# Second batch's value sums on four column strips, an early U3 copy and a later first late tile in a fused attention and two-layer network kernel

### Which function is being tuned?

```python
k_sum = k.reshape(B, H, nb, 32, D).max(axis=3)
v_sum = v.reshape(B, H, nb, 32, D).mean(axis=3)
scores_l = where(|i - j| < 16, scale * q @ k.T, -1e9)
scores_s = scale * q @ k_sum.T + log(32)
a = exp(scores_all - max); a = a / (sum(a) + 1e-9)
x = a @ concat([v, v_sum])               # (1536 tokens, 512)
x = (silu(x @ w_gate) * (x @ w_val)) @ w_out
h = x @ w_in                             # (1536, 2048)
out = where(h >= 1, h, where(h <= -1, 0, (h + 1)**2 / 4)) @ w_out2
```

### Which lines change?

- Second batch's value sums: six matmuls of 128 output rows by 512 columns, in four places between products, become twelve of 32 rows by 256 columns in one place ahead of p1(0). Four consecutive ones write four strips of 32 rows of one bank, two for the blocks of each half of the tokens (early, late) times two for the halves of the columns. The values of the tokens are loaded in other pairs to match. ScalarE copies the result (256 columns) at once, and the transfers into `v_a` are four on the queue of SyncE, no longer two on ScalarE's.
- Denominators: the addition of 1e-9 is now a reduction over `total` and a constant second column.
- The last two output pairs of the first batch are copied by ScalarE, no longer by VectorE.
- In the first phase U3 (the sum behind p7) is copied behind the exponentials of its own unit and ahead of the silu, no longer at the start of the next unit.
- Tile 12's transposes come behind p7(1), and its values (with the scores of tile 14) behind p2(2).
- The first batch's value sums stand one tile earlier.

```diff
@@ -34,6 +34,7 @@
 VCH = S // P
 RING = 4
 SEL0 = WIN + (VCH - 1) * (P // BLOCK)
+VHALF = NB // 2
 MASKS = 3
 SELECTS = 5
 
@@ -71,7 +72,7 @@
 SLOTS_T = 9
 
 VALUES_AT = {7: (0, 1), 8: (2, 3), 9: (4, 5), 11: (6, 7)}
-SUMS_WITH = {3: (0, 1), 4: (2, 3), 5: (4, 5)}
+SUMS_WITH = {2: (0, 1), 3: (2, 3), 4: (4, 5)}
 SUMS_AT = ((2, 4), (4, 8), (8, TILES))
 
 
@@ -151,7 +152,8 @@
         q_a = at("q_a", 177152, [4, PAIRS, QT])
         q_d = at("q_d", 75776, [4, PAIRS, QT])
         k_a = at("k_a", 185344, [4, COLS // SUB, PAIRS, SUB])
-        v_sum = at("v_sum", 193536, [B, DM])
+        v_sum = at("v_sum", 193536, [DM])
+        v_part = at("v_part", 195584, [DM // 2])
         masked = at("masked", 197632, [2, PAIRS, COLS])
         sel = at("sel", 201728, [SEL0 - WIN + P])
         rel = at("rel", 203776, [2, S])
@@ -160,10 +162,10 @@
         ident = at("ident", 210944, [P])
         k_sum = at("k_sum", 211456, [B, 2, PAIRS, SUB])
         neg_max = at("neg_max", 212480, [RING, PAIRS])
-        total = at("total", 212544, [RING, PAIRS])
-        denom = at("denom", 212608, [RING, PAIRS])
-        inv = at("inv", 212672, [RING, PAIRS])
-        half = at("half", 212736, [1])
+        total = at("total", 212544, [RING, PAIRS, 2])
+        denom = at("denom", 212672, [RING, PAIRS])
+        inv = at("inv", 212736, [RING, PAIRS])
+        half = at("half", 212800, [1])
 
         ps = ctx.enter_context(nc.psum_tensor("ps", [P, 8, 512], F32))
         bank = [ps[:, i] for i in range(8)]
@@ -253,7 +255,7 @@
         v_pair_sums = sem("v_pair_sums")
         v_first_sums = [sem(f"v_first_sums{j}") for j in range(len(SUMS_AT))]
         v_late_loaded = [sem(f"v_late_loaded{j}") for j in range(2)]
-        v_late_sums = [sem(f"v_late_sums{j}") for j in range(2)]
+        v_late_sums = sem("v_late_sums")
         scores_done = sem("scores_done")
         masked_ready = sem("masked_ready")
         exp_done = sem("exp_done")
@@ -264,6 +266,7 @@
         prob_t_ready = sem("prob_t_ready")
         attn_done = sem("attn_done")
         first_out = sem("first_out")
+        last_out = sem("last_out")
         late_out = sem("late_out")
 
         t_ready = sem("t_ready")
@@ -372,8 +375,9 @@
 
             def load_v_tok(b):
                 src = v_rows[b, WINDOW:WINDOW + S, :].rearrange("(c p) d -> p c d", p=P)
-                for c in range(0, VCH, 2):
-                    sp.dma_start((v_tok_a, v_tok_b)[b][:, c:c + 2], src[:, c:c + 2]).then_inc(v_tok_loaded[b][c // 2], 16)
+                for c in range(VCH // 2):
+                    pair = slice(c, VCH, VCH // 2) if b else slice(2 * c, 2 * c + 2)
+                    sp.dma_start((v_tok_a, v_tok_b)[b][:, pair], src[:, pair]).then_inc(v_tok_loaded[b][c], 16)
 
             def load_q(pr):
                 q, c0 = q_first(pr)
@@ -384,8 +388,19 @@
                 if j == 0:
                     sp.wait_ge(v_sum_ready, 1)
                 c0, c1 = SUMS_AT[j]
-                sp.dma_start(v_s[WIN:, c0:c1], v_sum[WIN:, 0].unsqueeze(1).to_broadcast([P - WIN, c1 - c0, DM])
+                sp.dma_start(v_s[WIN:, c0:c1], v_sum[WIN:].unsqueeze(1).to_broadcast([P - WIN, c1 - c0, DM])
                              ).then_inc(v_first_sums[j], 16)
+
+
+            def place_late_sums():
+                sp.wait_ge(v_sum_ready, 2)
+                sp.wait_ge(trans_done, LAST_A)
+                for j in range(4):
+                    late, y = divmod(j, 2)
+                    n = P - WIN - VHALF if late else VHALF
+                    row = WIN + late * VHALF
+                    part_of = v_part[BLOCK * j:BLOCK * j + n].unsqueeze(1).to_broadcast([n, 4, DM // 2])
+                    sp.dma_start(v_a[row:row + n, :, y * (DM // 2):(y + 1) * (DM // 2)], part_of).then_inc(v_late_sums, 16)
 
             def load_qk(pr):
                 t0 = 2 * pr - TILES
@@ -476,6 +491,7 @@
             load_late(6)
             load_w(3)
             load_late(7)
+            place_late_sums()
             load_w(4)
             load_w(5)
             load_late(8)
@@ -506,18 +522,28 @@
 
         @block.tensor
         def _(pe):
-            def value_sums(b, i):
+            def first_value_sums(i):
                 if i == 0:
                     pe.wait_ge(sel_ready, 1)
-                    if b:
-                        pe.wait_ge(masked_ready, LAST_A - 1)
                 if i % 2 == 0:
-                    pe.wait_ge(v_tok_loaded[b][i // 2], 16)
+                    pe.wait_ge(v_tok_loaded[0][i // 2], 16)
                 c0 = SEL0 - WIN - i * (P // BLOCK)
-                last = nc.tensor.matmul(v_sum_ps[b][:], sel[:, c0:c0 + P], (v_tok_a, v_tok_b)[b][:, i],
-                                        start=i == 0, stop=i == VCH - 1)
+                last = nc.tensor.matmul(v_sum_ps[0][:], sel[:, c0:c0 + P], v_tok_a[:, i], start=i == 0, stop=i == VCH - 1)
                 if i == VCH - 1:
                     last.then_inc(v_sum_done, 1)
+
+
+            def late_value_sums():
+                pe.wait_ge(masked_ready, LAST_A - 1)
+                for i in range(VCH // 2):
+                    pe.wait_ge(v_tok_loaded[1][i], 16)
+                    c0 = SEL0 - i * (P // BLOCK)
+                    for j in range(4):
+                        late, y = divmod(j, 2)
+                        last = nc.tensor.matmul(v_sum_ps[1][BLOCK * j:BLOCK * j + BLOCK, 0:DM // 2], sel[:, c0:c0 + BLOCK],
+                                                v_tok_b[:, late * (VCH // 2) + i, y * (DM // 2):(y + 1) * (DM // 2)],
+                                                start=i == 0, stop=i == VCH // 2 - 1)
+                last.then_inc(v_sum_done, 1)
 
             def first_scores(s):
                 dst = score_banks(s)
@@ -568,8 +594,8 @@
                     for j, (c0, _) in enumerate(SUMS_AT):
                         if s == c0:
                             pe.wait_ge(v_first_sums[j], 16)
-                    if pr in (FIRST, FIRST + 1):
-                        pe.wait_ge(v_late_sums[pr % 2], 16)
+                    if pr == FIRST:
+                        pe.wait_ge(v_late_sums, 64)
                 pe.wait_ge(prob_t_ready, s + 1)
                 for x in range(2):
                     for half, row in ((0, 0), (1, 1), (1, 0), (0, 1)):
@@ -634,7 +660,7 @@
                 elif k:
                     pe.wait_ge(*evacuated(k - 1, (2, 5)[r]))
                 else:
-                    pe.wait_ge(first_out, FIRST - 1 + r)
+                    pe.wait_ge(last_out, r + 1)
                 product(v_ps(u), u, W_S1, X_T1, True)
 
             def p7(u):
@@ -763,7 +789,7 @@
                 for i in now[1:]:
                     first_values(i)
                 for i in SUMS_WITH.get(s, ()):
-                    value_sums(0, i)
+                    first_value_sums(i)
             first_transposes(LAST_A - 3)
             first_values(8)
             first_transposes(LAST_A - 2)
@@ -771,12 +797,9 @@
             first_transposes(LAST_A - 1)
             first_values(10)
             first_values(11)
-            value_sums(1, 0)
-            value_sums(1, 1)
+            late_value_sums()
             p1(0)
             p2(0)
-            value_sums(1, 2)
-            value_sums(1, 3)
 
             for k in range(PHASES):
                 u1 = PH_U0[k] + PH_LEN[k] - 1
@@ -786,11 +809,13 @@
                     if u >= 2:
                         p1(u)
                         p2(u)
+                    if late and r == 2:
+                        values(LAST_A, tile_out(AT1))
+                        late_scores(LAST_A + 2)
                     if r:
                         p4(u - 1)
                     p6(u)
                     if late and r == 0:
-                        value_sums(1, 4)
                         p1(1)
                         p2(1)
                     if r:
@@ -798,14 +823,13 @@
                     if late and r >= 2:
                         late_transposes(LAST_A + r - 1)
                     p5(u)
-                    if late and r == 0:
-                        value_sums(1, 5)
                     if late and r == 1:
-                        late_transposes(LAST_A)
                         late_scores(LAST_A + 1)
                     p7(u)
                     if late and r == 0:
                         late_scores(LAST_A)
+                    elif late and r == 1:
+                        late_transposes(LAST_A)
                     elif late:
                         values(LAST_A + r - 1, tile_out(AT1))
                         if u < u1:
@@ -830,15 +854,15 @@
 
         @block.scalar
         def _(act):
-            def copy_v_sum(b):
-                act.wait_ge(v_sum_done, b + 1)
-                nc.scalar.activation(v_sum[WIN:, b], v_sum_ps[b][WIN:, :], ACT.Copy).then_inc(v_sum_ready, 1)
-
-            def place_late_sums(j):
-                act.wait_ge(v_sum_ready, 2)
-                act.wait_ge(trans_done, LAST_A)
```

(39 more changed lines are left out.)

### What does the profiler show before the change?

How to read it: one execution, slowest core, us unless ns; L and a number is a source line. 1 busy time by engine, 2 the same in 40 slices (tenths; PEclk the granted TensorE clock), 3 DMA queues, 4 the chain that set the end, 5 groups by cost and what they waited for, 6 DMA issues and landing times.

```text
span 607.6 us, 10568 instructions
## 1 busy us (share of the span) xinstructions
PE 586.6 (97%) x3912; PEld 541.0 (89%) x3912; DVE 468.9 (77%) x906; ACT 362.5 (60%) x733; POOL 86.3 (14%) x80
## 2 busy tenths in 40 slices
PE   3989899999999999999999999999999999999997
PEld 3667789989899999999999999998878899998886
DVE  5589789888685768877776767998998479979833
ACT  4685887797754455666634545665655356655522
POOL 3660223433310002223210000000000000000000
PEclk9999999999999999999999999999999999999999
DMA  9894533433122112223212112321211323002112
GB/s 330 209 334 140 147 110 100 139 119 110 53 53 70 53 35 70 71 69 122 87 53 70 53 34 70 123 86 39 68 52 53 139 70 122 2 35 71 69 53 104
DMA packets 31330, 57.50 MB, mean 95 GB/s; under 512 B 3184, under 2 KB 5744, under 8 KB 31280
## 3 DMA queue, kind: packets, MB, share of 16 engines
q1 hardware_dynamic: 31120, 56.57, 28.8%
q10 hardware_dynamic: 160, 0.26, 0.2%
HBM read 52.23 MB, written 3.15 MB: 91 GB/s over the span
## 4 chain that ended last, share of the span: by engine, by line
PE 77%; DVE 9%; ACT 8%; issue 3%; DMA 1%; POOL 0%; ACTq 0%; POOLq 0%; SPq 0%; DVEq 0%
PE ps L589 41%; PE ps L735 18%; PE ps L701 15%; ACT prob L852 2%; ACT prob_s L852 1%; ACT L957 1%; DVE hid_lo L1242 1%; PE ps L517 1%; PE ps L557 1%; DMA k_raw<-k_t_dram 1%; DVE rel L1248 1%; DVE h L1251 1%; DVE x_lo L1174 1%; DVE masked L1128 1%; DVE t_late L1166 1%
## 5 line engine op out<-in xcount | busy, mean ns | idle before, releaser
L589 PE MATMUL ps<-x_hi,w_hi 128*128 128x384 f32 x560 | 191.1, 341 | 2.8 <-ACT part L942 1.5
L589 PE MATMUL ps<-x_lo,w_hi 128*128 128x384 f32 x560 | 187.4, 335 | 0.0
L589 PE MATMUL ps<-x_hi,w_lo 128*128 128x384 f32 x560 | 187.3, 334 | 0.0
L589 PEld LDWEIGHTS ps<-x_hi,w_hi 128*128 128x128 f32 x560 | 105.1, 188 | 9.5 <-issue 5.2
L589 PEld LDWEIGHTS ps<-x_hi,w_lo 128*128 128x128 f32 x560 | 105.2, 188 | 0.6 <-issue 0.5
L589 PEld LDWEIGHTS ps<-x_lo,w_hi 128*128 128x128 f32 x560 | 105.1, 188 | 0.0
L971 ACT ACTIVATE wout_hi<-wout_raw 128x512 fp32r<-128x512 f32 x56 | 35.3, 631 | 95.1 <-PE ps L735 52.0
L735 PE MATMUL ps<-wout_hi,hid_hi 128*128 128x512 f32 x192 | 74.8, 390 | 0.8 <-DVE wout_lo L1236 0.8
L735 PE MATMUL ps<-wout_hi,hid_lo 128*128 128x512 f32 x192 | 75.2, 392 | 0.1
L735 PE MATMUL ps<-wout_lo,hid_hi 128*128 128x512 f32 x192 | 74.8, 389 | 0.0
L1236 DVE TENSOR_TENSOR wout_lo<-wout_raw,wout_hi 128x512 fp32r<-128x512 f32 x56 | 38.6, 689 | 40.0 <-ACT wout_hi L971 39.6
(11 more groups left out here) (121 smaller groups left out, 929.3 us busy)
## 6 DMA issues: line engine op xcount, KB each, us to landing
w_raw<-w_dram SPq DMA_DIRECT2D x80, 256.0 KB, 2.9
wout_raw<-w_dram SPq DMA_DIRECT2D x56, 256.0 KB, 2.6
out_dram<-y_out SPq DMA_DIRECT2D x12, 256.0 KB, 2.1
v_s<-v_rows_dram SPq DMA_DIRECT2D x6, 384.0 KB, 12.2
v_a<-v_rows_dram SPq DMA_DIRECT2D x6, 384.0 KB, 3.4
v_tok_a<-v_rows_dram SPq DMA_DIRECT2D x3, 512.0 KB, 8.0
k_raw_b<-k_t_dram SPq DMA_DIRECT2D x3, 512.0 KB, 7.6
v_tok_b<-v_rows_dram SPq DMA_DIRECT2D x3, 512.0 KB, 10.0
```

The source lines that it names most:

```text
L589: last = nc.tensor.matmul(dst, lhs, rhs, start=start and kk == 0 and i == 0, stop=kk == 1 and i == 2, skip_group_check=not start)
```

### How fast was the old version?

| | |
|---|---|
| median of three (lowest, highest) | 608.24 us (607.99, 608.75) |
| the profiled execution: time, span | 609.53 us, 607.6 us |
| TensorE busy (PE) | 586.6 us, 97% |
| VectorE, ScalarE, GpSimd busy | 468.9, 362.5, 86.3 us |
| granted TensorE clock | 1.0 throughout |
| TensorE busy in 40 to 50, 50 to 60, 60 to 70 us | 8.84, 9.37, 8.65 us |
| VectorE busy in the same stretches | 9.16, 9.66, 6.55 us |
| TensorE's waits in 158 to 172 us | 0.30, 0.87 and 0.18 us; from 72 to 158 us it is busy 98% or more |
| starts of the matmuls inside one product | 0.17 us apart |
| additions for the denominators (x24) | 6.5 us, 0.16 to 0.88 us each |
| VectorE's copies of the first batch's last two output pairs | 0.68 us each, at 42.96 and 46.87 us |

### Faster or slower?

Change in run time: -0.42%.

The new kernel takes 606.46 us (median of 22 executions, 603.6 to 609.27), the kernel before 608.79 us (22 executions beside them). The ratio is 0.9958, 95% interval 0.9944 to 0.9972: 2.6 us or 0.42% less.

A forecast was written before the change was run, and what follows sets the result against it. The prediction took TensorE, busy 97% of the span, as the bound, so gains must come from its idle or replaced time. Terms 0.5 + 2.4 = 2.9 us gave 605.3 us, range 603.8 to 607.4.

The forecast's parts named there:

- the shorter value sums are off the path: Second batch's value sums: TensorE work falls from about 5 to 1.4 us, most of the saving becoming idle time before the third product.
- 0.5 us from VectorE's relief: Up to 58.55 us: two 0.68 us copies leave VectorE and short reduces replace additions, moving the third product; 0.5 us gained.
- 2.4 us between 58 and 71 us: From 58.55 to 70.80 us: 2.4 us of TensorE waits go, 0.98 us for late tile's probabilities, most of the rest U3.
- a gain behind 72 us: Beyond 72 us: TensorE has almost no waits, so the earlier gain is kept; no further gain was counted.
- The strongest counter-case: Early U3 copy makes ScalarE wait ahead of its silu; ten units lose 0.3 us each, about 609.5 us; slower given 0.06.

### Why was the prediction right, and what it left out?

**The measured gain of 2.6 us is the early U3 copy.** With that copy alone in the kernel before, the ratio of times to the kernel before was 0.9959 (2.5 us less); with everything but it in the new kernel, 0.9998; with the whole change, 0.9958. U3 is the sum behind the product p7, and the next unit's p4 needs its copy. In every second unit before, ScalarE did the copy behind a table load of 1.28 us and a silu of 0.53 us. Moved ahead of both, it takes the period of two units from 18.75 to 18.35 us, and the stretch from tile 13's to tile 22's transposes from 84.76 to 82.64 us. The rest of the change gained in some places and lost in others, and its sum is about nothing.

**Right: the shorter value sums are off the path.** The prediction said that four strips at once cut about 5 us of TensorE work to 1.4 us and that most of it turns into idle time, since the third product waits for VectorE. The instructions start within 1.43 us, and waits of 1.51 and 1.40 us for the low parts of X opened behind them. With the old sums back in the new kernel the ratio was 0.9959 against 0.9958.

**Right in size: 0.5 us from VectorE's relief.** The prediction gave it to two copies that leave VectorE and to short reduces in place of additions. The third product came from 50.11 to 49.59 us and p4 of unit 0 from 58.55 to 58.04 us in the profiled executions. The reduces have no share in it: with the additions back in the new kernel the third product starts 5.32 us behind the start of the sums, with the reduces 5.31 us, in the kernel before 5.82 us. That leaves the copies, which were not put back alone.

**Mis-sized: 2.4 us between 58 and 71 us.** The prediction took 2.4 us of waits to go there, 0.98 us of them for the late tile's probabilities and most of the rest for U3. By tile 13's transposes 1.55 us had been gained since the start, so 1.04 us here. The 0.98 us wait for the late tile's probabilities did go, but with that tile back in its old place only 0.44 us were lost up to tile 13. The early U3 also gave only 0.44 us here (without it p4 of unit 0 and tile 13 stood at 58.19 and 73.07 us, with it at 58.04 and 72.48 us): p4 of unit 1 could start sooner, and then p6 waited for the copy of p1, which still stood behind the table load. The only listed wait for U3 behind p4 of unit 0 was 0.17 us, at 70.80 us. The prediction took all waits of the stretch as removable and did not ask which copy would be late next.

**Missed: a gain behind 72 us.** The prediction held that TensorE has almost no waits there and that the gain is only kept. The idle of 0.17 us in every second unit was read as nothing; its unit was 0.41 us longer than its neighbour, since the idle is listed against modelled ends of matmuls, while the starts lie 0.42 us further apart than without the wait. Five longer units of nine made 2.1 us. In the profiled spans (607.6 to 603.9 us) the pieces are 0.5 + 1.04 + 2.12 = 3.7 us.

**Missed: what the first batch costs.** The prediction gave no place to the first batch's value sums, now one tile earlier. SyncE issues the transfers of these sums, and behind them the second batch's loads, when they are ready; in the new kernel the issues begin at 22.81 us instead of 25.13 us. The lines are busy times from 24 to 34 us before, after, and with the sums back in their old place: the stretch and its length, busy time and instructions of TensorE's matmuls, its weight loads, VectorE, ScalarE and GpSimd, then the granted clock, the share of the DMA engines and GB/s.

```profile
24.00:34.00 10.00, 9.66 (x255) 7.97 (x255) 7.75 (x43) 8.16 (x34) 7.08 (x7) 1.00 0.75 184
```

```profile
24.00:34.00 10.00, 8.75 (x226) 7.28 (x223) 7.22 (x53) 9.07 (x38) 7.84 (x7) 1.00 0.89 238
```

```profile
24.00:34.00 10.00, 9.66 (x242) 7.61 (x240) 7.41 (x42) 8.17 (x35) 7.07 (x7) 1.00 0.75 177
```

The DMA engines carry more in this time, and TensorE then stands still in the middle of tile 10's scores for 1.33 us (0.17 us before; 1.72 to 2.77 us in four other kernels with the early sums, whose DMA share from 24 to 28 us was 0.97 to 1.06, the new kernel's 0.71). In the profiled execution this cost next to nothing: the second batch's sums start at 44.28 us, with the first sums back in their old place at 44.22 us, and both spans are 603.9 us. The cost lies in other executions: the new kernel's 11 with a mean clock of 0.999 or 1.0 have a median of 605.4 us, the 11 with 0.997 or less one of 607.4 us. A mean of 0.997 over 606 us is, as an estimate, 3.6 us at half the clock, one of 0.994 twice that. No execution of the latter 11 was traced. The traced executions of three other kernels with the early sums, with mean clocks of 0.991 to 0.997, have such stretches (in the one with the additions back, a clock of 0.57 from 31 to 35 us and of 0.51 from 38 to 44 us, behind stalls of 1.55 and 1.81 us).

With the first sums alone back in their old place the stall was 0.18 us, all 6 executions had a mean clock of 1.0, and the ratio was 0.9926: 1.9 us better than the new kernel by the ratios, whose intervals just touch, and 0.9 us by the medians, on a chip on which the kernel before took 1.2 us more. So that part of the change cost about 1 to 2 us. It fits that the kernel with all but the early U3 copy, 1.0 us ahead of the one before at tile 13 in its profile (73.07 against 74.03 us), had no net gain: its seven executions at a mean clock of 0.999 or 1.0 have a median of 608.0 us, the five at 0.997 or less one of 611.2 us, beside 609.1 us for the kernel before.

By the Trainium skill, page "TensorE: Matmul & The Clock Gate", section "What's actually happening", the array's clock is let down to 1.2 GHz when the engine has been idle and comes back when it is busy. The traces here agree: in stretches of 1 us the granted clock is 1.00 or 0.50 (2.4 or 1.2 GHz) but for those in which it changes, and each low stretch in the profiled executions lies behind a stall.

**The number was in part luck.** 2.9 us had been forecast and 2.6 us were measured, but from other terms: the stretch from 58 to 71 us brought 1.0 us instead of 2.4 us, the stretch behind 72 us 2.1 us instead of nothing, and the first batch took about 1 to 2 us back.

**The strongest counter-case did not occur.** It was that ScalarE, waiting for p7 ahead of its silu, would cost 0.3 us a unit. All units between tile 13's and tile 22's transposes take 9.17 to 9.20 us, and none did better than 9.16 us before. Its time was also added up wrongly: 608.24 - 1.45 + 3.0 gives 609.8 us, not 609.5 us.

**Open.** What TensorE waits for in the middle of tile 10 isn't shown: the program has no wait there, and the profile says "issue". It would fit a transfer of TensorE's own instructions that is slow beside full DMA queues: the same instruction is late in seven of the eight profiled kernels (by 0.17 to 2.77 us; with the early U3 copy alone in the kernel before it is not), and one transfer of 0.02 MB on an instruction queue runs a little ahead of it, from 30 to 33 us before and after. This was not tested. By the Trainium skill, page "Runtime: NRT & Kernel Launch", section "Instruction fetch mechanics", an engine refills its instruction memory in blocks through a DMA queue of its own, mostly hidden.

Also not explained is a second level of the kernel before. Of 34 executions of it on one chip 17 took 607.8 to 608.8 us (spans near 606.1 us) and 17 took 609.4 to 610.7 us (near 608.0 us), nearly all at a mean clock of 1.0, and the four at 0.997 are among the shorter ones; so the mean clock alone doesn't tell the time. With the early U3 copy alone there are two levels again, 2 to 3 us lower (spans of 603.3 to 604.3 and of 605.3 to 606.0 us), so the copy's gain doesn't hang on them. The rest of the change does: the profiled execution of the kernel before (609.53 us) is of the longer level. Beside the shorter one (median 608.2 us) the executions at a mean clock of 0.999 or 1.0 of the kernel with all but the early U3 copy (median 608.0 us) gain only 0.2 us. The pieces of 0.5 and 1.04 us ahead of 72 us are thus shown against the longer level only.

### What carries over to other kernels?

Where units repeat, compare the distance of one landmark from unit to unit: a wait of 0.17 us in the list was a unit 0.41 us longer, and there were five such units. A copy that the busiest engine needs goes ahead of a table load, and the next one behind the load is then the one to look at. A saving in TensorE work between waits is worth only what the wait behind it leaves, and work moved earlier can also release loads earlier, so look at what its consumers' transfers will run into.

### What was not expected of the hardware?

- Stalls of 1.55 to 2.77 us of TensorE were followed by 3 to 7 us near half the clock in three profiled executions, while stalls of 1.33 and 2.33 us in two others were not, nor was one of 1.47 us at 29 us in one of the three. Executions of one kernel differ too: the new one's mean clocks are 1.0 to 0.994.
- Four 32-column strips at once: 24 instructions of 256 columns start within 1.43 us, 12 of 512 columns are 0.43 us apart (5.1 us), a factor of 3.6 for the same sums.
- A reduce of two columns (149 to 163 ns) was steadier than the addition that it replaced (152 to 878 ns, median 164 ns).
- The transfers of the first sums landed in 2.6 to 4.1 us before and in 3.5 to 4.2 us in the new kernel, but in 7.9 to 8.9 us in the new kernel with the additions back, where they were issued 3 us earlier than before (from 22.1 us) beside DMA engines with a share of 1.05 to 1.08.
